# Long runs for keys and queries, whole value windows and on-chip block means in the attention stage of a fused kernel

## The diff under test

Keys and queries are loaded with six consecutive rows of a head on each partition (runs of 1,536 bytes in place of 256) into `k_raw` and `q_raw`, for two heads in one issue. A copy regroups them into `k_side` and `q_side`: VectorE (keys) and ScalarE (queries) for pairs 0 to 2, GpSimd for pairs 3 to 7. The copies out of PSUM put the columns back in order, with a stride of six on the side that they write. The padding goes from 15 to 16 columns, and a head's value windows of 96 rows, overlapping, come in one issue (two issues for the first and the last head), into four slots used in turn. Block sums are taken in four chunks of 96 rows, stay on chip and are copied from `v_mean` into the windows; chunk 0 is shared by VectorE and GpSimd as before, and chunks 1 to 3 are GpSimd's. The zeroing of the window tiles goes, but for one corner. The second pair's transposes and moves are put in another order, and the scores wait for the block maxima only ahead of the matmuls that read them. The diff, cut:

```diff
-NEAR = QS + 2 * (WIN - 1)
-SUM0 = 96
+PAD = WIN
+NEAR = QS + 2 * PAD
+SUM0 = NEAR
 COLS = SUM0 + NSUM
-PAD = WIN - 1
 TILES = S // P
 GT = 3
 PAIRS = B * H // 2
 CH = P
+RAW = 3
+VSLOTS = 4
+VCH = 4
+VROWS = B * H * NSUM // VCH
...
-        mean_dram = nc.dram_tensor("mean_rows", [B * H * NSUM, D], F32).ap()
...
-        v_blk = sb("v_blk", [P, 3, BLOCK * D], scope=first)
+        v_blk = sb("v_blk", [VROWS, VCH, BLOCK * D], scope=first)
         first.close()
         w_raw = sb("w_raw", [P, 2 * PIECES, PIECE])
+        early = ExitStack()
+        k_raw = [sb(f"k_raw{i}", [P, 2, TILES, D], scope=early) for i in range(2)]
+        q_raw = [sb(f"q_raw{i}", [P, 2, TILES, D], scope=early) for i in range(2)]
+        early.close()
...
-        q_heads = q.rearrange("b h (j p) d -> p (b h) j d", p=P)
-        k_heads = k.rearrange("b h (j p) d -> p (b h) j d", p=P)
-        v_heads = v.rearrange("b h (i r) d -> r (b h) i d", r=QS)
-        v_blocks = v.rearrange("b h (n t) d -> (b h n) (t d)", t=BLOCK).rearrange("(c p) x -> p c x", p=P)
-        mean_heads = mean_dram.rearrange("(h n) d -> n h d", n=NSUM)
+        q_rows = q.rearrange("b h (p j) d -> p (b h) (j d)", p=P)
+        k_rows = k.rearrange("b h (p j) d -> p (b h) (j d)", p=P)
+        v_blocks = v.rearrange("b h (n t) d -> (b h n) (t d)", t=BLOCK).rearrange("(c p) x -> p c x", p=VROWS)
+
+        def v_windows(head, row, rows, sub0, subs):
+
+            return bass.AP(v.tensor, v.offset + (head * S + sub0 * QS + row - PAD) * D,
+                           [[D, rows], [QS * D, subs], [1, D]])
...
+            def load_raw(pair):
+
                 par = pair % 2
-                for dst, src, loaded, turned in ((k_side, k_heads, k_loaded, 2), (q_side, q_heads, q_loaded, 3)):
-                    if pair >= 2:
-                        sp.wait_ge(qk_filled, 3 * (pair - 2) + turned)
-                    for hh in range(2):
-                        sp.dma_start(dst[par][:, :, hh, :], src[:, 2 * pair + hh, :, :]).then_inc(loaded[par], 16)
-
-            def load_near(it, par, free=False):
-
-                if not free:
-                    sp.wait_ge(pv_done, 2 * (2 * it + par) - 2)
-                slot = v_slot(it, par)
+                for dst, src, loaded, copied, spread in ((k_raw, k_rows, k_loaded, k_regrouped, k_regrouped_pool),
+                                                         (q_raw, q_rows, q_loaded, q_regrouped, q_regrouped_pool)):
+                    if pair >= RAW + 2:
+                        sp.wait_ge(spread, pair - 1 - RAW)
+                    elif pair >= 2:
+                        sp.wait_ge(copied, pair - 1)
+                    sp.dma_start(dst[par][:, :, :, :].rearrange("p h j d -> p h (j d)"),
+                                 src[:, 2 * pair:2 * pair + 2, :]).then_inc(loaded[par], 16)
...
+            def load_windows(pair):
+
+                slot = pair % VSLOTS
+                if pair >= VSLOTS:
+                    sp.wait_ge(pv_done, 2 * (pair - VSLOTS) + 2)
                 dst = v_win[slot]
                 for hh in range(2):
-                    src = v_heads[:, bass.ds(4 * it + 2 * par + hh, 1), :, :]
-                    sp.dma_start(dst[PAD:PAD + QS, :, hh, 0:D], src[:, 0, :, :]).then_inc(v_loaded[slot], 16)
-                    sp.dma_start(dst[0:PAD, 1:SUBS, hh, 0:D], src[QS - PAD:QS, 0, 0:SUBS - 1, :])\
-                      .then_inc(v_loaded[slot], 16)
-                    sp.dma_start(dst[PAD + QS:NEAR, 0:SUBS - 1, hh, 0:D], src[0:PAD, 0, 1:SUBS, :])\
-                      .then_inc(v_loaded[slot], 16)
-
-            def load_means(it, par):
-
-                slot = v_slot(it, par)
-                if it > 0:
-                    sp.dma_start(v_win[slot][SUM0:COLS, 0, :, 0:D], mean_heads[:, 4 * it + 2 * par:4 * it + 2 * par + 2, :])\
-                      .then_inc(means_loaded[slot], 16)
-                    return
+                    head = 2 * pair + hh
...
+                        sp.dma_start(dst[0:NEAR, :, hh, 0:D], v_windows(head, 0, NEAR, 0, SUBS))\
+                          .then_inc(v_loaded[slot], 16)
...
+            def load_means(pair, subs=1):
+
+                sp.wait_ge(means_made, pair // 2 + 1)
                 for hh in range(2):
-                    mean = mean_heads[:, bass.ds(4 * it + 2 * par + hh, 1), :]
-                    sp.dma_start(v_win[slot][SUM0:COLS, :, hh, 0:D], mean.broadcast_to([NSUM, SUBS, D]))\
-                      .then_inc(v_loaded[slot], 16)
-
-            load_qk(0)
-            sp.dma_start(emb_sb[:, :], emb).then_inc(emb_loaded, 16)
-            sp.dma_start(v_blk[:, 0, :], v_blocks[:, 0, :]).then_inc(vb_loaded[0], 16)
+                    row = NSUM * (2 * pair + hh) % VROWS
+                    src = v_mean[row:row + NSUM, pair // 2:pair // 2 + 1, :]
+                    sp.dma_start(v_win[pair % VSLOTS][SUM0:COLS, 0:subs, hh, 0:D], src.broadcast_to([NSUM, subs, D]))\
+                      .then_inc(means_loaded[pair % VSLOTS], 16)
+
+            load_raw(0)
+            load_blocks(0)
+            load_raw(1)
+            load_windows(0)
+            load_raw(2)
...
-            sp.wait_ge(zeros_made, 1)
-            load_near(0, 0, free=True)
-            load_qk(1)
-            sp.wait_ge(zeros_made, 2)
-            load_near(0, 1, free=True)
-            sp.wait_ge(mean_made, 1)
-            sp.dma_start(mean_dram[0:P, :], v_mean[:, 0, :]).then_inc(means_stored[0], 16)
-            sp.dma_start(v_blk[:, 1, :], v_blocks[:, 1, :]).then_inc(vb_loaded[1], 16)
-            sp.wait_ge(means_stored[0], 16)
-            load_means(0, 0)
-            load_means(0, 1)
-            load_qk(2)
-            sp.dma_start(v_blk[:, 2, :], v_blocks[:, 2, :]).then_inc(vb_loaded[2], 16)
-            load_qk(3)
-            sp.wait_ge(late_zeros_made, 1)
-            sp.wait_ge(means_stored[1], 16)
-            for it in range(1, PAIRS // 2 - 1):
-                for par in range(2):
-                    load_near(it, par)
-                    if it == 1 and par == 1:
-                        sp.wait_ge(means_stored[2], 16)
-                    load_means(it, par)
-                    load_qk(2 * it + 2 + par)
-            for par in range(2):
-                load_near(PAIRS // 2 - 1, par, free=True)
-                load_means(PAIRS // 2 - 1, par)
+            load_means(0, subs=SUBS)
+            load_windows(1)
+            load_means(1, subs=SUBS)
+            load_blocks(1)
+            load_raw(3)
+            load_windows(2)
+            load_raw(4)
+            load_windows(3)
+            load_blocks(2)
+            load_means(2)
+            load_means(3)
+            load_raw(5)
+            load_windows(4)
+            load_raw(6)
+            load_blocks(3)
+            load_means(4)
+            load_windows(5)
+            load_means(5)
+            load_raw(7)
+            for pair in range(6, PAIRS):
+                load_windows(pair)
+                load_means(pair)
...
-            for i in range(2, 4):
-                pool.memset(v_win[i][:, 0, :, :], 0.0)
-                after(pool.memset(v_win[i][:, SUBS - 1, :, :], 0.0))
-                after(pool.memset(v_win[i][QS:SUM0, :, :, :], 0.0))
-                after(pool.memset(v_win[i][0:SUM0, :, :, D:D + 1], 1.0))
-                after(pool.memset(v_win[i][SUM0:COLS, :, :, D:D + 1], float(BLOCK)))
-            pool.sem_inc(late_zeros_made, 1)
...
-            for c in (1, 2):
+            def sum_chunk(c):
                 pool.wait_ge(vb_loaded[c], 16)
+                end_waits()
                 width = BLOCK * D // 2
                 while width > D:
                     after(pool.tensor_tensor(v_blk[:, c, 0:width], v_blk[:, c, 0:width],
                                              v_blk[:, c, width:2 * width], ALU.add))
                     width //= 2
-                after(pool.tensor_tensor(v_mean[:, c, :], v_blk[:, c, 0:D], v_blk[:, c, D:2 * D], ALU.add))
-                pool.dma_start(mean_dram[c * P:(c + 1) * P, :], v_mean[:, c, :]).then_inc(means_stored[c], 16)
-
+                pool.tensor_tensor(v_mean[:, c, :], v_blk[:, c, 0:D], v_blk[:, c, D:2 * D], ALU.add)\
+                    .then_inc(means_made, 1)
+
+            def regroup(pair):
+
+                par = pair % 2
+                for side, raw, loaded, regrouped, turned in ((k_side, k_raw, k_loaded, k_regrouped_pool, 2),
+                                                             (q_side, q_raw, q_loaded, q_regrouped_pool, 3)):
+                    pool.wait_ge(loaded[par], 16 * (pair // 2 + 1))
+                    pool.wait_ge(qk_filled, 3 * (pair - 2) + turned)
+                    end_waits()
+                    pool.tensor_copy(side[par][:, :, :, :].rearrange("p j h d -> p h j d"), raw[par][:, :, :, :])\
+                        .then_inc(regrouped, 1)
+                    pool.wait_ge(regrouped, pair + 1 - RAW)
+                    end_waits()
+
+            regroup(3)
+            sum_chunk(1)
...
```

(151 more changed lines are left out.)

27 lines of the change are left out of this document (11 added, 16 removed).

## The program it belongs to

```python
batch, n_heads, seq, head_dim = (2, 8, 768, 64)
block, window = (32, 16)
k_sum = k.reshape(B, H, nb, block, D).max(axis=3)
v_sum = v.reshape(B, H, nb, block, D).mean(axis=3)
scores_l = scale * q @ k.T          # kept where |i - j| < window
scores_s = scale * q @ k_sum.T + log(block)
a = softmax(concat(scores_l, scores_s))
attn = a @ concat(v, v_sum)
# attn as [1536, 512] rows -> experts (512 -> 1024 -> 512), argmax routing
# -> relu(x @ w_in) ** 2 @ w_out    (512 -> 2048 -> 512)
```

## The kernel as it stood

| what | before |
|---|---|
| median of three runs | 543.25 us |
| the profiled execution, its own time | 544.5 us |
| its span, mean granted TensorE clock | 542.7 us, 0.975 |
| PE busy, of the span | 515.9 us, 95% |
| PE busy, 0 to 15 / 15 to 30 / 30 to 45 / 45 to 60 us | 9.40 / 6.28 / 14.46 / 13.86 us |
| granted clock in the same stretches | 0.79 / 0.61 / 0.80 / 1.00 |
| DMA share in the same stretches | 0.82 / 0.99 / 0.75 / 0.88 |
| DMA rate in the same stretches | 184 / 201 / 183 / 178 GB/s |
| packets under 512 B, of 83,394 | 47,345 |
| one `k_side` load, 192 KB, issue to landing | 3.2 us |
| one `v_blk` load, 1024 KB, issue to landing | 6.9 us |
| start of the first rows' transposes for expert 0 | 100.88 us |

### Profiler output for the unedited kernel

One profiled execution on the slowest core, in us unless ns is written; L12 is line 12 of the kernel. 1 busy time (PEld: TensorE's weight loads), 2 busy tenths in 40 slices (PEclk: granted clock), 3 DMA queues, 4 the chain that ended last, 5 costly groups with the idle time before them and its releaser, 6 DMA issues.

```text
span 542.7 us, 9586 instructions
## 1 busy us (share of the span) xinstructions
PE 515.9 (95%) x3866; PEld 443.4 (82%) x3866; DVE 263.0 (48%) x434; ACT 221.5 (41%) x405; POOL 89.2 (16%) x123
## 2 busy tenths in 40 slices
PE   6579988799999999999999999999999999999997
PEld 5467877698999989899888888888888888888885
DVE  5547768677656867556762222234232333222222
ACT  3336656545675765436651212133222233222221
POOL 3673121202563121352010000000000000000000
PEclk8579999899999999999999999999999999999999
DMA  7996879795959858697410000040000012000002
GB/s 180 208 204 147 182 155 289 260 358 164 329 167 369 278 180 301 194 335 240 165 63 0 1 0 1 2 153 0 1 0 1 2 39 79 0 1 0 1 0 77
DMA packets 83394, 69.53 MB, mean 128 GB/s; under 512 B 47345, under 2 KB 67825, under 8 KB 82969
## 3 DMA queue, kind: packets, MB, share of 16 engines
q1 hardware_dynamic: 79896, 57.36, 35.8%
q0 software_dynamic: 3456, 11.60, 6.2%
HBM read 58.88 MB, written 10.06 MB: 127 GB/s over the span
## 4 chain that ended last, share of the span: by engine, by line
PE 85%; DMA 5%; SPq 4%; DVE 3%; issue 1%; POOL 1%; ACT 1%; DVEq 0%; POOLq 0%
PE psum L929 26%; PE psum L931 25%; PE psum L930 25%; SPq L375 2%; PE psum L777 1%; PE psum L923 1%; DMA mean_rows<-v_mean 1%; DMA x_rows_sb<-x_rows,gather_tab 1%; PE psum L715 1%; DMA v_blk<-in_v 1%; PE psum L1033 1%; PE psum L757 1%; POOL v_blk L578 1%; DMA k_side<-in_k 1%; PE psum L842 1%
## 5 line engine op out<-in xcount | busy, mean ns | idle before, releaser
L1746 DVE TENSOR_TENSOR h_sq<-h_relu 128x512 f32<-128x512 f32 x48 | 33.2, 691 | 140.2 <-ACT h_relu L1313 140.2
L1313 ACT ACTIVATE h_relu<-psum 128x512 f32<-128x512 f32 x48 | 28.7, 598 | 145.8 <-PE psum L931 145.8
L929 PE MATMUL psum<-wb_hi,h_hi 128*128 128x512 f32 x208 | 82.5, 397 | 0.1
L931 PE MATMUL psum<-wb_hi,h_lo 128*128 128x512 f32 x208 | 81.1, 390 | 0.0
L930 PE MATMUL psum<-wb_lo,h_hi 128*128 128x512 f32 x208 | 81.0, 389 | 0.0
L929 PE MATMUL psum<-x_hi,win_hi 128*128 128x512 f32 x192 | 74.9, 390 | 0.0
L930 PE MATMUL psum<-x_lo,win_hi 128*128 128x512 f32 x192 | 74.7, 389 | 0.0
L931 PE MATMUL psum<-x_hi,win_lo 128*128 128x512 f32 x192 | 74.7, 389 | 0.0
L929 PE MATMUL psum<-x_hi,wa_hi 128*128 128x256 f32 x224 | 63.8, 285 | 0.0
L931 PE MATMUL psum<-x_hi,wa_lo 128*128 128x256 f32 x224 | 63.4, 283 | 0.0
L930 PE MATMUL psum<-x_lo,wa_hi 128*128 128x256 f32 x224 | 63.4, 283 | 0.0
(11 more groups left out here) (209 smaller groups left out, 849.0 us busy)
## 6 DMA issues: line engine op xcount, KB each, us to landing
w_raw<-in_moe_w SPq DMA_DIRECT2D x56, 512.0 KB, 5.9
win_raw<-in_moe_w_in POOLq DMA_DIRECT2D x8, 512.0 KB, 7.1
w_raw<-in_moe_w_out SPq DMA_DIRECT2D x8, 512.0 KB, 4.0
k_side<-in_k SPq DMA_DIRECT2D x16, 192.0 KB, 3.2
q_side<-in_q SPq DMA_DIRECT2D x16, 192.0 KB, 4.7
v_blk<-in_v SPq DMA_DIRECT2D x3, 1024.0 KB, 6.9
v_win<-in_v SPq DMA_DIRECT2D x16, 192.0 KB, 3.1
x_rows<-x_all SPq DMA_DIRECT2D x8, 384.0 KB, 5.6
```

Of the source, the lines that this page charges most:

```text
L929: pe.matmul(o, l_hi, r_hi, start=start, stop=False)
L931: return pe.matmul(o, l_lo, r_hi, start=False, stop=stop)
L1313: act.activation(h_relu[f % 2][:, :], ps_h2[:, f % 2, :], ACT.Relu).then_inc(relu_made, 1)
L1746: dve.tensor_tensor(h_sq[f % 2][:, :], h_relu[f % 2][:, :], h_relu[f % 2][:, :], ALU.mult)\
```

## Measured

Run time stayed within half a per cent, up by 0.37%.

The changed kernel takes 545.05 us (median of 20 runs, 542.2 to 551.25) where the kernel before takes 543.64 us (20 runs, 541.64 to 545.23). The ratio is 1.0037, with a 95% interval of 1.002 to 1.0053: 0.2 to 0.5% slower, not faster.

What follows compares the result with a forecast made beforehand. The prediction took loads to bound only the first 50 us of attention, and TensorE the steps after. It summed 11 - 1 - 2 = 8 us of gain and forecast 535.5 us, 8 times in 10 between 531 and 541.

Steps and rivals of the forecast that it cites:

- 11 us of head start: Attention stage: values of pair 2 start near 38 us in place of 49.28, 11 us earlier.
- First means in place at 20 to 21 us, values of pair 0 at about 21: Start of attention: first block means ready at 20 to 21 us, values of pair 0 at about 21, before 31.33.
- Pair 2 two steps of 8.1 us later, near 38: Attention, pair 0 to pair 2: two steps of 8.1 us bring the values of pair 2 near 38 us.
- About 1 us for the first regrouping: Ahead of the first transposes: regrouping keys and queries costs about 1 us of the gain.
- GpSimd's chain ends at 38 to 40 us and costs 2 us: Ahead of pair 2's values: regrouping pairs 3 and 4, a chunk's sums and spreading end at 38 to 40 us, costing 2.
- The steady steps stay TensorE's: Later attention steps: still bound by TensorE at about 8.1 us each, and the experts behind move with them.
- The strongest way named to the other side: Attention steps: GpSimd's chain and strided PSUM copies exceed 8.1 us, seven steps lose over 1 us each; about 549 us.

Runs made afterwards that it cites:

- second profile: The changed kernel profiled again with no edit: this profile at 544.93 us; the run's median 545.27 us, ratio 1.0055 to the kernel before.
- two orders of work turned: Changed kernel, pair 3 loaded earlier and regrouped by VectorE and ScalarE, chunk 1 loaded before the means' wait, spreading before sums: 545.02 us, ratio 1.004.
- slower profile: The first profiled execution of the changed kernel, no edit, the slowest of its runs: 551.25 us.

## Afterwards

### Why the prediction was wrong

The forecast was 535.5 us (531 to 541), by a sum of 11 us of head start less 3 us. The kernel took 545.05 us and was 0.37% slower than before.

**The main cause: between pair 0 and pair 3 TensorE stood still for 10.4 us, and that used up the early start.** TensorE goes through eight pairs of heads; for each it makes scores of keys and queries and, last, the values. From the first values of pair 0 to those of pair 3 the kernel before takes 26.1 us, with 1.1 us of stops. The changed kernel took 37.4 us in its second profile: 2.9 us of stops for the block means of pair 2, 1.4 us for keys, 0.9 us in small stops, 5.2 us in two stops inside the scores for which the profile names no releaser, and some 2 us of matmuls at half speed. The loads themselves did get quicker: SyncE issued the keys of pair 5 at 42.2 us in place of 52.5 and those of pair 6 at 44.7 in place of 59.7, and in the first 60 us the DMA engines moved 211 GB/s against 187.

Curing one wait brought the next. With GpSimd's sums cut short and the means of pairs 2 and 3 issued ahead of a set of value windows and a block chunk, pair 2 started at 38.13 us, just where the forecast had put it, and then two stops inside the scores, of 3.23 and 2.87 us, took most of it back: the first transposes for the experts started at 99.07 us, against 101.40 in the changed kernel and 100.88 before. With every wait for block means of pairs 2 to 7 taken out, but all the data still loaded, the queue was busy 99.5% of the first 60 us, stops of 2.47 and 2.15 us without a releaser lay between pairs 2 and 3, and the first transposes started at 101.30 us. With 2.36 MB of block loads taken out as well, these stops fell to 1.08 us, and the first transposes started at 92.97 us, 7.9 us ahead of the kernel before, the size of gain that was forecast. So the amount of data in the queue matters, and it acts here mostly through the unnamed stops. This is shown by one profile of each kernel, whose difference of 8.3 us is above the 5.3 us by which two profiles of the changed kernel differed. That data is all of it is not shown: with two orders of work turned and everything still loaded and summed, no unnamed stop was over 0.31 us and pair 3 started at 53.45 us, 4 us ahead of the kernel before, though the whole kernel took 545.02 us: from the values of pair 4 to the first transposes for the experts, across the routing and the gather, it took 39.0 us in place of 35.4.

Point by point:

- *First means in place at 20 to 21 us, values of pair 0 at about 21.* Right: the values started at 19.95 and 22.56 us, against 31.33 before.
- *Pair 2 two steps of 8.1 us later, near 38.* This is the step that failed. It took the pace of steps that had all they needed and laid it on steps that had not. Pair 2 started at 44.52 us (48.47 in the slower profile), pair 3 at 57.31 (60.98), against 49.28 and 57.40 before. The term of 11 us was worth 4.8 us at pair 2 and 0.1 us at pair 3. Between the values of pair 0 and those of pair 2 lay stops of 2.9 us for the means of pair 2, 2.3 us inside the scores and 2.0 us for keys and a copy, and in the step from pair 2 to pair 3 (12.8 us in place of 8.1) a second stop of 3.0 us and matmuls at half speed. The rate of the loads was never compared with what each step needs: a sixth of the packets for keys and queries was taken as if it made everything in the queue quick. A `k_raw` load of 384 KB landed 7.1 us (median) after its issue, a `k_side` load of 192 KB in 3.2 us before, no faster by the byte in the queue in which it stood; for queries it was 5.2 us for 384 KB against 4.7 us for 192 KB. The Trainium skill's page "DMA: Bandwidth & Descriptors", section "Why small descriptors are slow (HBM only)", gives a 256-byte descriptor on this chip an overhead of 27% (11 cycles for 8). The trace agrees in direction and allows that size: the rate of the first 60 us rose by 13%, that of 25 to 40 us, with the DMA engines full in both, by 25% (198 to 248 GB/s), and 15,895 of the 19,889 packets are still under 512 bytes.
- *About 1 us for the first regrouping.* Measured: VectorE's copy of the keys takes 0.56 us (median), ScalarE's of the queries 0.83 us. Right in size.
- *GpSimd's chain ends at 38 to 40 us and costs 2 us.* It ended at 44.4 us and at 48.4 us. GpSimd's own work was sized rightly (a chunk's sums 5.4 us, a copy 0.82 us, spreading 1.36 us). What was left out is the queue: the means of pair 2 landed 5 us after they had been summed, and TensorE waited 2.9 us for them where 2 us had been forecast. Cutting the sums alone left pair 2 at 46.12 and pair 3 at 57.28 us: the means then waited for their issue and in the queue.
- *The steady steps stay TensorE's.* Missed for the step from pair 2 to pair 3 (12.8 us), right from pair 3 on: 8.13 us a step. The strongest way named to the other side, strided copies and GpSimd making each step longer, did not happen, although the copies out of PSUM did get slower. The copies into `k_t` before (duration min/median/max in ns):

```profile
L1113 ACT COPY k_t<-psum x8: 568/586/587, 8.7 to 75.5; 128x512 f32<-128x512 f32 x8
L1354 DVE COPY k_t<-psum x8: 401/414/425, 9.0 to 77.7; 128x256 f32<-128x256 f32 x8
```

and after:

```profile
L1161 ACT COPY k_t<-psum x8: 1055/1090/1121, 6.4 to 75.2; 128x512 f32<-128x512 f32 x8
L1417 DVE COPY k_t<-psum x8: 592/620/626, 7.7 to 77.4; 128x256 f32<-128x256 f32 x8
```

The first line of each is ScalarE's copy of 512 columns, median 586 against 1090 ns; the second is VectorE's of 256, 414 against 620 ns. The Trainium skill's page "SBUF — State Buffer", section "Door 1: The DMA port swizzle", says that SBUF has lines of 16 bytes, and that each access that crosses to a new line pays a penalty. The trace agrees: the new copies write with a step of six floats (24 bytes) and take 1.5 to 1.9 times as long. The steps from pair 3 on did not get longer: TensorE is what they wait for.

*Why slower, and not the same.* The waits now lie behind the values of pair 0, where they stop a TensorE that ran at the full clock, and after some of them it ran at half speed for a while (granted clock 0.71 in the 5 us behind a 2.92 us stop, 1.00 in the 5 us from 55 us on, behind one of 2.96 us). In the slower of two profiles pair 3's keys were regrouped at 33.72 in place of 29.89 us, and at the experts that had grown to 5.3 us. The runs of the changed kernel spread over 9 us, those of the kernel before over 3.6 us. That this spread makes up the 1.4 us of the median is argued from these two profiles, not shown.

*The stops inside the scores.* They cost up to 6.1 us of a run; in the kernel before there is no unnamed stop over 0.3 us. TensorE most likely waits there for its own instructions. In the nine profiles of the changed kernel's order of loads and its variants (all but the one with two orders turned) one of these stops lies at the same matmul, behind 18 of the 24 that multiply keys and queries in the scores made just ahead of pair 3's values, and each goes with one 16 KB instruction transfer. The second profile from 53 to 54 us, where its stop of 2.96 us lies:

```profile
q8 instruction: 1, 0.02, 7.7%
```

Over these nine profiles the stop grows nearly one for one with how late the transfer is. Counted from the second group of values of pair 2, a transfer that started 0.13 us later went with a stop of 0.41 us, 0.69 with 1.08, 1.5 to 2.0 with 1.65 to 2.15, 2.90 with 2.96 and 3.14 with 3.23 us. All 13 stops without a releaser of over 0.3 us between 25 and 60 us in the ten profiles, other than those ahead of the values, end 2.4 to 2.9 us after the start of such a transfer. The Trainium skill's page "Runtime: NRT & Kernel Launch", section "Instruction fetch mechanics", says that instructions come in blocks of 16 KiB by a DMA queue of the sequencer, and that this is mostly hidden. The size agrees; if these stops are that fetch, it was not hidden here.

*What stays open.* Why the transfer comes late. In the second profile none came from 41.7 to 53.5 us, and SyncE's queue was busy 95.5% of 41.7 to 53 us; the kernel before has one every 5 to 7 us from 34 us on. With 2.36 MB of loads left out the stop shrank; but with two orders turned a transfer came in time though the DMA share was 1.10. No run took the transfer apart from the loads, so that data holds it up is argued only.

### What to carry to other kernels

Before a head start is put into a sum, write down what each later step needs (keys, windows, means and their way, and the instructions) and when the queue can have brought it, at the rate that the trace shows. A step's pace that was measured with everything in place does not hold where the steps are moved ahead into a stretch in which the DMA engines are full. When several waits in a row each go to something else as soon as one is cured, stop curing waits and take the load itself away in an experiment (here the value rows, loaded twice, once for windows and once for block sums). Where the profile names no releaser for a stop, look for an instruction transfer beside it.

### What the runs showed of the hardware

- An issue on SyncE's queue mostly took about 0.5 us, and up to 7.15 us in stretches in which the DMA engines were full (0.47 and 6.43 us for equal loads in one run). SyncE issued nothing else in that time, so even a small, urgent load (6 KB of means) was late twice: summed at 34.26 us, issued at 37.66, landed at 44.7.
- Stops of TensorE without a releaser, of 0.31 to 3.23 us, ended 2.4 to 2.9 us after the start of a 16 KB instruction transfer, in all 13 cases between 25 and 60 us that did not lie ahead of the values.
- A write to SBUF with a step of 24 bytes cost ScalarE 1.86 times and VectorE 1.5 times the time of the contiguous one (1090 for 586 ns, 620 for 414 ns); both read the same number of columns from PSUM.
- GpSimd copied 128 x 768 float32 in 0.82 us, as fast as ScalarE (0.83 us); VectorE took 0.56 us (median).
